# Pooled attention: k and q reach their transposed layout through 32-column loads and VectorE block transposes instead of TensorE transposes

## The diff under test

For all pairs but the first, k and q are loaded so that their head dimension lies in runs of 32 floats: k as 32 partitions by 36 runs for each head and each half of the dimension (four loads of 128-byte runs per pair instead of two of 256-byte runs), q as runs of 96 floats, that hold the 32 wanted columns of a row, 32 others and the 32 of the row behind it (four loads of 384-byte runs instead of two of 512-byte runs). VectorE then transposes every 32x32 block in place, in one instruction on 1152 columns for k and one on 576 for q, which leaves the dimension on the partitions and the keys in an order that the split undoes with a strided pattern. TensorE's transposes and their places in the PSUM ring are gone for the pairs 1 to 15. VectorE's transposes for the pair two ahead stand in its row phase, behind the item number 6; both splits stand where they stood, at the end of the half, and read SBUF. v is loaded in four parts. For pair 1 the transposes and splits stand on VectorE behind the early nat pieces (k) and behind the first s piece (q).

```diff
@@ -60,7 +60,11 @@
     SC = S // CHUNKS
     CT = SC // P
     QP, QJ = 96, SQ // 96
-    KB = 8
+    GROUP = 32
+    KEYS_EACH, QS_EACH = S // GROUP, SQ // GROUP
+    D_HALVES = D // GROUP
+    Q_RUN = D + GROUP
+    LOADS = 2 * D_HALVES
     STEPS = 2 * KT
     NATS = TILES * CHUNKS
     SCALE = D ** -0.5 / POOL
...
@@ -77,9 +81,13 @@
     EARLY_NATS = CHUNKS * (FIRST_TILES + 1)
     FIRST_HALF = 4
     FIRST_BUSY = 10
+    TURN_BEHIND = 6
 
     k_h = k.rearrange("b h (p j) d -> (b h) p j d", p=P)
     v_h = v.rearrange("b (x h) (p j) d -> (b x) p h (j d)", h=2, p=P)
+    k_rows = k.rearrange("b h (r j) d -> (b h) r j d", r=GROUP)
+    q_rows = q.rearrange("b h (c r a) d -> (b h) r c (a d)", r=GROUP, a=POOL)
+    v_groups = v.rearrange("b (x h) (r c j) d -> (b x) c r h (j d)", h=2, r=GROUP, c=P // GROUP)
     q_h = q.rearrange("b h (j p a) d -> (b h) p j (a d)", p=QP, a=POOL)
 
     def nats_at(n):
...
@@ -134,10 +142,12 @@
         def sem(name):
             return ctx.enter_context(nc.semaphore(name))
 
-        k_raw = [sb(f"k_raw{i}", [P, KT, 2, D]) for i in range(2)]
+        k_raw = [sb(f"k_raw{i}", [P, S]) for i in range(2)]
         v_raw = [sb(f"v_raw{i}", [P, 2, KT, D]) for i in range(2)]
-        q_raw = [sb(f"q_raw{i}", [QP, 2, QJ, POOL * D]) for i in range(2)]
-        q_sum = [sb(f"q_sum{i}", [QP, QJ, 2, D]) for i in range(2)]
+        q_raw = [sb(f"q_raw{i}", [P, QS_EACH * Q_RUN]) for i in range(2)]
+        q_sum = [sb(f"q_sum{i}", [P, SQ]) for i in range(2)]
+        first_k = k_raw[0][:, :].rearrange("p (j a d) -> p j a d", a=2, d=D)
+        first_q = q_raw[0][0:QP, 0:2 * QJ * POOL * D].rearrange("p (a j d) -> p a j d", a=2, d=POOL * D)
         k_hi = [sb(f"k_hi{i}", [P, S], F32R) for i in range(KQ)]
         k_lo = [sb(f"k_lo{i}", [P, S], F32R) for i in range(KQ)]
         q_hi = [sb(f"q_hi{i}", [P, SQ], F32R) for i in range(KQ)]
...
@@ -196,25 +226,41 @@
         @block.sync
         def _(sp):
             def load_q(p):
+                if p == 0:
+                    for side in range(2):
+                        sp.dma_start(first_q[:, side, :, :], q_h[side]).then_inc(q_in[0], 16)
+                    return
                 if p >= 2:
                     sp.wait_ge(pooled, p - 1)
+                to = q_raw[p % 2][:, :].rearrange("p (c d) -> p c d", d=Q_RUN)
                 for side in range(2):
-                    sp.dma_start(q_raw[p % 2][:, side, :, :], q_h[2 * p + side]).then_inc(q_in[p % 2], 16)
+                    for h in range(D_HALVES):
+                        at = GROUP * (D_HALVES * side + h)
+                        sp.dma_start(to[at:at + GROUP, :, :], q_rows[2 * p + side][:, :, GROUP * h:GROUP * h + Q_RUN]).then_inc(q_in[p % 2], 16)
 
             def load_first_k(c):
                 for side in range(2):
-                    sp.dma_start(k_raw[0][:, CT * c:CT * (c + 1), side, :], k_h[side][:, CT * c:CT * (c + 1), :]).then_inc(first_k_in[c], 16)
+                    sp.dma_start(first_k[:, CT * c:CT * (c + 1), side, :], k_h[side][:, CT * c:CT * (c + 1), :]).then_inc(first_k_in[c], 16)
 
             def load_k(p):
-                if p >= 2:
-                    sp.wait_ge(turned, turns(p - 2))
+                if p == 2:
+                    sp.wait_ge(turned, FIRST_PIECES)
+                elif p > 2:
+                    sp.wait_ge(low, turns(p - 3) + 1)
                 for side in range(2):
-                    sp.dma_start(k_raw[p % 2][:, :, side, :], k_h[2 * p + side]).then_inc(k_in[p % 2], 16)
+                    for h in range(D_HALVES):
+                        at = GROUP * (D_HALVES * side + h)
+                        sp.dma_start(k_raw[p % 2][at:at + GROUP, :].rearrange("p (j d) -> p j d", d=GROUP), k_rows[2 * p + side][:, :, GROUP * h:GROUP * (h + 1)]).then_inc(k_in[p % 2], 16)
 
             def load_v(p):
                 if p >= 2:
                     sp.wait_ge(pv_made, STEPS * (p - 1))
-                sp.dma_start(v_raw[p % 2][:, :, :, :].rearrange("p h j d -> p h (j d)"), v_h[p]).then_inc(v_in[p % 2], 16)
+                to = v_raw[p % 2][:, :, :, :].rearrange("p h j d -> p h (j d)")
+                if p == 0:
+                    sp.dma_start(to, v_h[0]).then_inc(v_in[0], 16)
+                    return
+                for c in range(P // GROUP):
+                    sp.dma_start(to[GROUP * c:GROUP * (c + 1), :, :], v_groups[p, c]).then_inc(v_in[p % 2], 16)
 
             load_q(0)
...
@@ -381,8 +417,6 @@
                 if n < LAST_HALF:
                     read(*LAST_FOURTH[n])
                     turn_max((n + 1) // 2, (n + 1) % 2)
-                for _, a, i in turn_at(n):
-                    turn(a, i)
                 for j in range(KT):
                     times_v(n // 2, KT * (n % 2) + j)
                     if j == 1 and 1 <= n <= LATE_HALF:
...
                     act.activation(k_hi[0][:, cols], frm[:, 0, 0:SC], ACT.Copy).then_inc(high, 1)
-                elif p == 0:
+                else:
                     act.activation(q_hi[0][:, SH:SQ], frm[:, 1, 0:SH], ACT.Copy, scale=SCALE).then_inc(high, 1)
-                elif i == 0:
-                    act.activation(k_hi[p % KQ][:, 0:KB * P].rearrange("p (a n) -> p a n", a=2), frm[:, :, :], ACT.Copy).then_inc(high, 1)
-                else:
-                    act.activation(q_hi[p % KQ][:, :].rearrange("p (a n) -> p a n", a=2), frm[:, :, 0:SH], ACT.Copy, scale=SCALE)
-                    act.activation(k_hi[p % KQ][:, KB * P:S], frm[:, 0, SH:SH + P], ACT.Copy).then_inc(high, 1)
...
+                    if n == 0 and at == 0:
+                        split(1, 1)
                 if n < LAST_HALF:
                     keep_row((n + 1) // 2, (n + 1) % 2)
-                for _, a, i in turn_at(n):
-                    split(a, i)
+                for p, i in turn_at(n):
+                    split(p, i)
                 if n == LATE_HALF:
                     guard(LATE_GUARD)
                 keep_o(n)
...
-                elif i == 0:
-                    dve.tensor_tensor(k_lo[p % KQ][:, 0:KB * P].rearrange("p (a n) -> p a n", a=2), frm[:, :, :],
-                                      k_hi[p % KQ][:, 0:KB * P].rearrange("p (a n) -> p a n", a=2).bitcast(F32), ALU.subtract).then_inc(low, 1)
-                else:
-                    dve.scalar_tensor_tensor(q_lo[p % KQ][:, :].rearrange("p (a n) -> p a n", a=2), frm[:, :, 0:SH], SCALE,
-                                             q_hi[p % KQ][:, :].rearrange("p (a n) -> p a n", a=2).bitcast(F32), ALU.mult, ALU.subtract)
-                    dve.tensor_tensor(k_lo[p % KQ][:, KB * P:S], frm[:, 0, SH:SH + P], k_hi[p % KQ][:, KB * P:S].bitcast(F32), ALU.subtract).then_inc(low, 1)
+
+            def turn(p, i):
+
+                if i == 0:
+                    dve.wait_ge(k_in[p % 2], 16 * LOADS * ((p + 1) // 2))
+                    dve.transpose(k_raw[p % 2][:, :], k_raw[p % 2][:, :]).then_inc(k_turned, 1)
+                else:
+                    dve.wait_ge(pooled, p + 1)
+                    dve.transpose(q_sum[p % 2][:, :], q_sum[p % 2][:, :]).then_inc(q_turned, 1)
+
+            def split(p, i):
+
+                dve.wait_ge(high, turns(p - 1) + i + 1)
+                if i == 0:
+                    dve.tensor_tensor(by_tile(k_lo[p % KQ]), by_group(k_raw[p % 2]), by_tile(k_hi[p % KQ]).bitcast(F32), ALU.subtract).then_inc(low, 1)
+                else:
+                    dve.scalar_tensor_tensor(q_lo[p % KQ][:, :], q_sum[p % 2][:, :], SCALE, q_hi[p % KQ][:, :].bitcast(F32), ALU.mult, ALU.subtract).then_inc(low, 1)
 
             def invert(n):
...
+            turn(1, 0)
+            split(1, 0)
             for n in range(LAST_HALF + 1):
-                for kind, a, i in row_phase(n):
+                for at, (kind, a, i) in enumerate(row_phase(n)):
                     read(kind, a, i)
+                    if n == 0 and at == 0:
+                        turn(1, 1)
+                        split(1, 1)
+                    if at == TURN_BEHIND:
+                        for p, piece in turn_at(n):
+                            turn(p, piece)
                 if n >= LATE_HALF:
                     for j in range(1, KT):
                         add_late(n, j)
                 if n >= 1:
                     invert(n - 1)
-                for _, a, i in turn_at(n):
-                    split(a, i)
+                for p, i in turn_at(n):
+                    split(p, i)
             invert(LAST_HALF)
             dve.wait_ge(inverted, LAST_HALF + 1)
             dve.wait_ge(o_kept, LAST_HALF + 1)
...
@@ -592,13 +650,16 @@
         @block.gpsimd
         def _(pool):
             def pool_q(p):
-                if p >= 2:
-                    pool.wait_ge(turned, turns(p - 2))
-                pool.wait_ge(q_in[p % 2], 32 * (p // 2 + 1))
+                if p == 2:
+                    pool.wait_ge(turned, FIRST_PIECES)
+                elif p > 2:
+                    pool.wait_ge(low, turns(p - 2))
```

(4 more changed lines are left out.)

## The computation

```python
B, H, S, D = 4, 8, 1152, 64
q_pool = q.reshape(B, H, S // 2, 2, D).mean(axis=3)
scores = (1.0 / np.sqrt(D)) * np.matmul(q_pool, k.transpose(0, 1, 3, 2))
attn = np.exp(scores - np.max(scores, axis=-1, keepdims=True))
attn = attn / (np.sum(attn, axis=-1, keepdims=True) + 1e-09)
x = np.matmul(attn, v)
# then, over 2304 tokens of 512: a mixture of 8 experts with a
# Sinkhorn gate, and a second one with 32 soft slots
```

## Where the time went without the edit

| | before |
|---|---|
| time, median of 3 runs | 1624.54 us (1624.29 to 1625.76) |
| the profiled execution: its time, its span | 1625.28 us, 1623.4 us |
| TensorE busy, matmuls | 1587.5 us, 98% of the span |
| VectorE / ScalarE / GpSimd busy | 1199.3 / 995.6 / 1020.3 us |
| stretch 200 to 300 us (attention): TensorE, VectorE, ScalarE, GpSimd busy | 100.00, 71.48, 48.55, 86.59 us |
| DMA, 0 to 60 us of the span | 19,018 packets, 17.23 MB, busy 99% of the 16 engines' time in 0 to 40 us, 78% in 40 to 80 us |
| DMA, 200 to 300 us | 11,416 packets, 5.54 MB, busy 25% |
| mean granted TensorE clock | 0.994 of full speed |

### One profiled run, no edit

One profiled execution on the slowest core, in us unless ns is written; L12 is line 12 of the kernel. 1 busy time (PEld: TensorE's weight loads), 2 busy tenths in 40 slices (PEclk: granted clock), 3 DMA queues, 4 the chain that ended last, 5 costly groups with the idle time before them and its releaser, 6 DMA issues.

```text
span 1623.4 us, 32669 instructions
## 1 busy us (share of the span) xinstructions
PE 1587.5 (98%) x12349; PEld 1193.2 (74%) x12349; DVE 1199.3 (74%) x1811; ACT 995.6 (61%) x1686; POOL 1020.3 (63%) x1391
## 2 busy tenths in 40 slices
PE   9999999999999999999999999999999999999956
PEld 7888888888876777777777777776777777777424
DVE  6877777677775598787888888878878888788201
ACT  4444544544546688676777776767777777777001
POOL 4788888888861187576665775757666656666000
PEclk9999999999999999999999999999999999999989
DMA  9723232232005555454544544545545555565998
GB/s 261 219 66 68 45 75 59 45 80 54 16 16 196 181 182 169 144 173 155 163 163 149 169 156 159 163 150 171 159 154 163 166 153 163 174 241 192 426 427 353
DMA packets 158253, 260.47 MB, mean 160 GB/s; under 512 B 46656, under 2 KB 65984, under 8 KB 153792
## 3 DMA queue, kind: packets, MB, share of 16 engines
q1 hardware_dynamic: 158096, 258.37, 49.4%
HBM read 252.71 MB, written 10.88 MB: 162 GB/s over the span
## 4 chain that ended last, share of the span: by engine, by line
PE 64%; DMA 3%; DVE 0%; ACT 0%; issue 0%; SPq 0%
PE ring L1225 50%; PE ring L1248 4%; PE ring L1283 4%; DMA wring<-in_moe_w_dram 3%; PE ring L1133 1%; PE ring L1144 1%; PE ring L1345 1%; PE ring L1231 1%; PE ring L1423 0%; PE ring L1368 0%; PE ring L1259 0%; ACT hring L1457 0%; PE ring L1275 0%; PE ring L1261 0%; PE ring L1400 0%; PE ring L1395 0%
## 5 line engine op out<-in xcount | busy, mean ns | idle before, releaser
L1777 POOL COPY h_t<-h_t 32x256 f32<-32x256 f32 x1072 | 602.4, 562 | 363.5 <-DVE h_t L1618 321.1
L1225 PE MATMUL ring<-w_hi,x_split 128*128 128x512 f32 x2304 | 739.8, 395 | 0.0
L1225 PEld LDWEIGHTS ring<-w_hi,x_split 128*128 128x128 f32 x2304 | 432.5, 188 | 129.6 <-issue 24.2
L1225 PE MATMUL ring<-w_lo,x_split 128*128 128x512 f32 x1152 | 450.0, 391 | 0.0
L1563 DVE TENSOR_TENSOR w_lo<-w_raw,w_hi 128x1024 fp32r<-128x1024 f32 x288 | 352.8, 1226 | 96.0 <-ACT w_hi L1450 95.8
L613 POOL TENSOR_TENSOR acc<-acc,pt 128x576 f32<-128x576 f32 x210 | 297.3, 1416 | 28.1
L1450 ACT ACTIVATE w_hi<-w_raw 128x1024 fp32r<-128x1024 f32 x288 | 301.8, 1051 | 0.2
L535 DVE TENSOR_REDUCE neg_part<-ring 116x2 f32<-116x768 f32 (+1 forms) x240 | 229.4, 958 | 45.2 <-PE ring L316 25.9
L1496 ACT ACTIVATE wring<-ring,pw 128x512 f32<-128x512 f32 x224 | 153.2, 687 | 154.0 <-PE ring L1225 152.7
L449 ACT ACTIVATE pt<-ring 128x576 f32<-128x576 f32 x288 | 181.7, 656 | 106.8 <-PE ring L333 106.8
L1225 PEld LDWEIGHTS ring<-w_lo,x_split 128*128 128x128 f32 x1152 | 216.4, 188 | 41.8
(11 more groups left out here) (213 smaller groups left out, 1716.3 us busy)
## 6 DMA issues: line engine op xcount, KB each, us to landing
w_raw<-in_moe_w_dram SPq DMA_DIRECT2D x288, 512.0 KB, 3.4
wring<-in_moe_w_dram SPq DMA_DIRECT2D x18, 1024.0 KB, 7.7
wring<-in_moe_w_dram SPq DMA_DIRECT2D x6, 2048.0 KB, 19.9
xraw<-in_moe_w_dram SPq DMA_DIRECT2D x6, 2048.0 KB, 21.4
q_raw<-in_q_dram SPq DMA_DIRECT2D x32, 288.0 KB, 5.7
v_raw<-in_v_dram SPq DMA_DIRECT2D x16, 576.0 KB, 4.6
k_raw<-in_k_dram SPq DMA_DIRECT2D x30, 288.0 KB, 7.3
hring<-in_moe_w_dram SPq DMA_DIRECT2D x3, 2048.0 KB, 21.6
```

Source lines behind the costliest of these rows:

```text
L1225: last = pe.matmul(h_ps[n % BANKS][:, :], a[:, k, toks], w[:, k, :], start=(k == 0 and m == 0), stop=(k == DK - 1 and m == 2))
L1777: last = pool.tensor_copy(block_out(v, a, c), block_in(v, a, c))
```

## Timing with the edit

| | before | after |
|---|---|---|
| time, median | 1624.41 us (1624.14 to 1625.76) | 1642.28 us (1641.12 to 1644.31) |
| the profiled execution's span | 1623.4 us | 1639.3 us |
| TensorE's matmuls, busy | 12,349, 1587.5 us | 12,124, 1579.2 us |
| DMA packets, of them under 512 bytes | 158,253, 46,656 | 211,771, 117,456 |
| first gate matmul behind attention | 497.9 us | 513.5 us |

The account below looks back on a forecast made before the run. The prediction took TensorE to bound attention, its transposes lying on the path. It summed -26 + 19.5 + 3.5 + 7 = +4 us and forecast 1628 us, range 1608 to 1640.

Parts of the forecast that it names:

- The transposes come off TensorE's path, -26 us: Attention, pairs 1 to 15: removing TensorE's transposes of k and q saves some 1.8 us a pair, 26 us in all.
- The transposes stall the ring, +19.5 us: Row phase: VectorE's transposes stall TensorE by about 1.0 us (k) and 0.4 us (q) in each of 14 pairs, +19.5 us.
- The start, +3.5 us: Start: pair 1 passes VectorE, ScalarE and VectorE in series, with twice the packets in front of it, costing 3.5 us.
- Pair 3 comes late, +7 us: Early loads: pair 3's k queues behind doubled packets while VectorE wants it about 6 us earlier than TensorE did, +7 us.
- The way to 1605 us: Strongest opposite case: ring and idle places absorb VectorE's transposes and pair 3 arrives in time, ending near 1605 us.

## Afterwards

### Why the prediction was wrong

The changed kernel takes 1642.3 us against 1624.4 us before, 17.9 us more; in the traces attention ends 15.6 us later. Forecast were 1628 us, in a range of 1608 to 1640, from a sum of +4 us.

The main cause of the outcome: VectorE's two block transposes stand in the middle of the row maxima, where TensorE can only go on once VectorE has read its ring of buffers. With them moved behind the maxima, and all loads left as the change has them, the kernel took 1626.0 us, 16.3 us less than the changed kernel and level with the one before (ratio 1.0006, 0.9997 to 1.0015). In the traces 7.4 us of this lie in the twelve pairs of the steady state and 7.4 us ahead of them. The second part rests on the short runs of the loads as well: there VectorE stops its maxima to wait for the k of pair 3, and TensorE stands still for 6.2 us. With k and q in longer runs alone, and the transposes left where they are, the kernel took 1632.5 us, 9.8 us less. The 16.3 and the 9.8 us overlap and cannot be added.

That the change gains nothing even with the transposes out of the way has another cause: the split of q into its low part has become longer, and TensorE waits for it. With no transposes on either engine the kernel took 1623.7 us, and a pair 29.77 us against 30.17 us before.

- **The transposes come off TensorE's path, -26 us, with only the ring's stalls to set against it.** The step that failed is that the split of q was put at no change, and TensorE's wait for it at nothing. It ends last ahead of the next pair, behind the reciprocal, and went from 0.70 to 1.67 us (from 0.98 us, if the small piece of k that used to follow it is counted). TensorE waits about 0.74 us for it in every pair, 9.4 us in all. Forecast for the steady state were -6.5 us, measured +2.7 us over twelve pairs: 9 of the 11.6 us by which the sum missed.
- **The two sizes in that sum.** TensorE's transposes were put at 1.8 us a pair and were worth 1.50 us (0.88 us for k, 0.62 us for q). The stalls were put at 1.4 us and measured 0.95 us (0.80 us for k, and only 0.15 us for q against 0.4). Both were too large, and the errors nearly cancel. So it is partly luck that the k half came out as forecast, 0.09 us shorter against 0.1 us. The q half was to be 0.4 us shorter and became 0.33 us longer, since the way from the product with the summed exponentials to the next pair grew from 4.01 to 4.79 us.
- **Why the split is slower.** It used to read PSUM and one SBUF tensor; now it reads SBUF alone, while GpSimd adds up exponentials in SBUF. Beside GpSimd's additions it takes 1.67 us, without them 0.70 us. Another form of it took 1.67 us too, and a form with one input 1.38 us against 0.40 us. Each is longer by just under 1 us, about what was left of the addition under way. The Trainium skill, in "GPSIMD Engine Reference", section "Specifications", says that GpSimd shares its SBUF interfaces with VectorE, with contention for instructions with two SBUF inputs or in a two-port mode; the trace agrees, and 1.67 against 0.70 us is what it came to. That one engine waits for the other's whole instruction is read from the ends of the rows: the split ended 0.60 us behind the end of GpSimd's addition in the changed kernel and again in the run without transposes (119.26 and 119.86 us). It was not isolated, as no run took GpSimd's additions away.
- **The transposes stall the ring, +19.5 us.** The mechanism holds (waits of about 0.55 us in the k half), the price does not: with the transposes left out altogether the pair period fell by 0.62 us and not by 1.4 us, and with the transposes moved behind the row phase, into time in which VectorE has little to do, it was the same 29.8 us. It fell by less than the 0.95 us of the stalls because TensorE's wait for the split of q then grew to 0.92 us.
- **The start, +3.5 us.** Measured 5.05 us. The serial chain of VectorE, ScalarE and VectorE for pair 1 was forecast together with doubled packets; with longer runs the third half still began 2.53 us late. How the rest divides is not settled, since the same loads let this half begin between 62.6 and 68.1 us in three runs.
- **Pair 3 comes late, +7 us.** Measured 7.8 us, of which the longer runs gave back 6.65 us. The mechanism was right, with one part that had not been seen: while TensorE stood still for 6.2 us, its granted clock fell from 1.00 to 0.50, and for 4 us behind it the pieces came every 1.92 us in place of 1.05 us. Issuing pair 3's loads earlier gave only 3.4 us; pair 2 then waited 5.08 us.
- **The way to 1605 us.** It was to open if the ring absorbed VectorE's transposes and pair 3 arrived in time. Even without any transposes the kernel took 1623.7 us; 12.2 us of that were TensorE's waits for the split of q.

### What to carry to other kernels

When an operand moves from PSUM to SBUF, price every instruction that reads it anew. Beside a busy GpSimd a subtraction or scaling on VectorE that reads SBUF alone took about 1 us longer here, while the block transposes did not, and that counts in full if the instruction stands last in a chain that TensorE waits for. Work handed to a second engine belongs where that engine waits for the first, not where the first waits for it: the same transposes cost 0.62 us a pair among the maxima and nothing behind them. Shorter runs of a load are free only where the DMA has time left and nobody waits for it: in the filled first 75 us longer runs gave 9 us back, but in the steady state, at a third of the DMA's time, nothing. A load that comes late costs most where the engine that waits for it holds up others meanwhile.

### What the runs showed of the hardware

- A VectorE block transpose in place of 128x1152 fp32 took 1.37 us, of 128x576 0.77 us, within 0.01 us in all runs and also beside GpSimd's additions.
- VectorE's instruction on 576 fp32 columns with inputs in SBUF: two inputs 0.70 us with no addition of GpSimd under way, 1.67 to 1.85 us beside its additions; one input 0.40 and 1.38 us. GpSimd's addition of 1.41 us took up to 2.36 us when it met one. With one input in PSUM: 0.70 us beside the same additions.
- DMA with k in runs of 128 and q of 384 bytes: between 200 and 300 us the hardware queue moved 23,822 packets and 6.41 MB in 34.6% of the engines' time; with 256 and 512 bytes, before the change (v in 2304 bytes in both), 11,404 packets and 5.37 MB in 24.1%. The Trainium skill, in "DMA: Bandwidth & Descriptors", section "Specifications", gives 512 bytes as the least size for line rate; the trace agrees in direction: 1.44 times the time for 1.19 times the bytes.
- TensorE's granted clock fell to 0.50 in waits of 3.2 and 6.2 us, and stayed at 1.00 through the waits under 1 us in every pair.
